# Second feed-forward: each tile's down-projection two up-projections later, gate and convolution of two tiles interleaved

## The edit

TensorE now issues, in the second feed-forward, up-projection n+2 and then down-projection n, over both items in one unrolled sequence of 16 tiles. ScalarE does the ReLU and middle tap of tile n (`front`) and then the sigmoid and the high split of tile n-1 (`open_gate`, `high_gated`); VectorE does the taps of tile n (`convolve`) and then the product and low split of tile n-1 (`gate_and_split`). The copy of the down weights' high part (`high_B`) comes behind `high_gated`. The tap weights have a semaphore pair of their own and are loaded ahead of the down weights. The totals of item 1 are taken by VectorE ahead of tile 0's product. Lines left out are marked with "..."; the removed lines of VectorE and of the loads are not shown.

```diff
+            def load_taps(f, n, par):
+                if n >= 2:
+                    sp.wait_ge(conv_done, n - 1)
+                sp.dma_start(conv_sb[par][:], conv_tiles[f]).then_inc(taps_loaded[par], 16)
...
+            for n in [n for n in range(N2) if n not in (FF2 + 2, FF2 + 3)]:
+                f = n % FF2
+                load_A(f, BASE + n, n % 2, 2)
+                load_taps(f, n, n % 2)
+                load_B(f, BASE + n, n % 2, 2)
...
+            for n in range(N2):
+                tile(BASE + n, n % 2, 2, tail=n + 2 >= N2)
+                if 1 <= n <= SPREAD:
+                    spread_sums(n - 1, B - 1)
...
-                if mlp == 2:
-                    act.wait_ge(rawB_loaded[par], 16 * (g + 1) + 16 * (g + 1 - SECTIONS[B][0] // 2))
-                    act.wait_ge(relu_done, n + 1)
-                    if not (isinstance(n, int) and n == 0):
-                        act.wait_ge(conv_done, n)
-                    for cols in parts:
-                        nc.scalar.activation(conv_mid[:, cols], h_pad[par][:, 1:S + 1][:, cols], ACT.Copy,
-                                             scale=conv_sb[par][:, 1:2]).then_inc(mid_done, 1)
-                    high_B(e, g, par, mlp)
-                if not tail:
-                    high_A(e + 2, g + 1, par)
-                if mlp == 2:
-                    if not (isinstance(n, int) and n == 0):
-                        act.wait_ge(gated_done, 2 * n)
-                    for i, half in enumerate(HALVES):
-                        if i < len(parts):
-                            act.wait_ge(conv_done, n + i + 1)
-                        nc.scalar.activation(gate[:, half], conv_all[:, half], ACT.Sigmoid).then_inc(gate_done, 1)
-                    act.wait_ge(down_done, e - 1)
-                    for i, half in enumerate(HALVES):
-                        act.wait_ge(gated_done, 2 * n + i + 1)
-                        last = nc.scalar.copy(hid_hi[par][:, half], gated[:, half])
-                        last.then_inc(half_hi_done, 1)
...
+            def front(n, halved=False):
+
+                e, par = BASE + n, n % 2
+                act.wait_ge(up_done, e + 1)
+                if n >= 2:
+                    act.wait_ge(gated_done, 2 * n - 2)
+                nc.scalar.activation(halves(h_pad[par][:, 1:S + 1]), hidden, ACT.Relu).then_inc(relu_done, 1)
+                act.wait_ge(taps_loaded[par], 16 * (n // 2 + 1))
+                act.wait_ge(relu_done, n + 1)
+                if n:
+                    act.wait_ge(conv_done, n)
+                for cols in HALVES if halved else (slice(0, S),):
+                    nc.scalar.activation(conv_mid[:, cols], h_pad[par][:, 1:S + 1][:, cols], ACT.Copy,
+                                         scale=conv_sb[par][:, 1:2]).then_inc(mid_done, 1)
+
+            def open_gate(n, halved=False):
+
+                if n:
+                    act.wait_ge(gated_done, 2 * n)
+                for i, half in enumerate(HALVES):
+                    if i == 0 or halved:
+                        act.wait_ge(conv_done, n + i + 1)
+                    nc.scalar.activation(gate[:, half], conv_all[:, half], ACT.Sigmoid).then_inc(gate_done, 1)
+
+            def high_gated(n):
+
+                act.wait_ge(down_done, BASE + n - 1)
+                for i, half in enumerate(HALVES):
+                    act.wait_ge(gated_done, 2 * n + i + 1)
+                    nc.scalar.copy(hid_hi[n % 2][:, half], gated[:, half]).then_inc(half_hi_done, 1)
...
+            for n in range(N2):
+                e, last = BASE + n, n == N2 - 1
+                front(n, halved=last)
+                if n >= 2:
+                    open_gate(n - 1)
+                if n + 2 < N2:
+                    high_A(e + 2, e // 2 + 1, n % 2)
+                if n >= 2:
+                    high_gated(n - 1)
+                if n == FF2 + 1:
+                    take_out(0)
+                if last:
+                    open_gate(n, halved=True)
+                high_B(e, e // 2, n % 2)
+                if n == 0:
+                    open_gate(0)
+                    high_gated(0)
+                if 2 <= n <= 1 + KT // 2:
+                    for j in (2 * n - 4, 2 * n - 3):
+                        high_total(B - 1, j)
+            high_gated(N2 - 1)
+            take_out(B - 1)
...
+            def convolve(n, halved=False):
+
+                par = n % 2
+                for i, cols in enumerate(HALVES if halved else (slice(0, S),)):
+                    dve.wait_ge(mid_done, n + i + 1)
+                    nc.vector.scalar_tensor_tensor(conv_left[:, cols], h_pad[par][:, 0:S][:, cols],
+                                                   conv_sb[par][:, 0:1], conv_mid[:, cols], ALU.mult, ALU.add
+                                                   ).then_inc(dve_chain, 1)
+                    dve.wait_ge(dve_chain, CHAIN2 + n + i + 1)
+                    if i == 0 and n:
+                        dve.wait_ge(gate_done, 2 * n)
+                    nc.vector.scalar_tensor_tensor(conv_all[:, cols], h_pad[par][:, 2:S + 2][:, cols],
+                                                   conv_sb[par][:, 2:3], conv_left[:, cols], ALU.mult, ALU.add
+                                                   ).then_inc(conv_done, 1)
+
+            def gate_and_split(n):
+
+                par, e = n % 2, BASE + n
+                for i, half in enumerate(HALVES):
+                    dve.wait_ge(gate_done, 2 * n + i + 1)
+                    if i == 0:
+                        dve.wait_ge(hid_lo_done, e)
+                    nc.vector.tensor_tensor(gated[:, half], h_pad[par][:, 1:S + 1][:, half], gate[:, half],
+                                            ALU.mult).then_inc(gated_done, 1)
+                dve.wait_ge(down_done, e - 1)
+                for i, half in enumerate(HALVES):
+                    dve.wait_ge(half_hi_done, 2 * n + i + 1)
+                    nc.vector.tensor_tensor(hid_lo[par][:, half], gated[:, half],
+                                            hid_hi[par][:, half].bitcast(F32), ALU.subtract
+                                            ).then_inc((half_lo_done, hid_lo_done)[i], 1)
...
+            for n in range(N2):
+                convolve(n, halved=n == N2 - 1)
+                if n == 0:
+                    total_up(B - 1, BASE)
+                    gate_and_split(0)
+                if n >= 2:
+                    gate_and_split(n - 1)
+                if n == FF2 + 1:
+                    take_out(0)
+            gate_and_split(N2 - 1)
+            take_out(B - 1)
...
-                with pe.Fori(0, tiles // 2 - 1 - ends) as g:
...
-                if ends:
-                    up(NE - 2, 0, b)
-                    down(NE - 3, 1, mlp, tiles=range(2))
-                    up(NE - 1, 1, b)
-                    down(NE - 3, 1, mlp, tiles=range(2, NT))
-                    down(NE - 2, 0, mlp)
...
+            def up2(n):
+                if n == FF2:
+                    pe.wait_ge(total_lo, KT * B)
+                up(BASE + n, n % 2, n // FF2)
+
+            def down2(n, tiles=range(NT)):
+                s = B + n // FF2
+                down(BASE + n, n % 2, 2, first=n % FF2 == 0, before=SECTIONS[s - 1], tiles=tiles,
+                     closing=n % FF2 == FF2 - 1)
+
+            mlp_now[0] = 2
+            up2(1)
+            for n in range(N2 - 4):
+                up2(n + 2)
+                down2(n)
+            up2(N2 - 2)
+            down2(N2 - 4, tiles=range(2))
+            up2(N2 - 1)
+            down2(N2 - 4, tiles=range(2, NT))
+            for n in range(N2 - 3, N2):
+                down2(n)
...
```

More of the change, by code:

```diff
@@ L211, in build @@
         rawB_loaded = pair("rawB_loaded")
+        taps_loaded = pair("taps_loaded")
         wA_hi_done = sem("wA_hi_done")
@@ L272, in build @@
         NE = at
+        BASE = SECTIONS[B][0]
+        N2 = NE - BASE
         HALVES = (slice(0, HALF), slice(HALF, S))
@@ L378, in _ @@
             load_both(1, 1, 1, 1, wait=False)
[L379 to L394, removed]
+            for at, tiles, b, mlp in SECTIONS[:B]:
+                with sp.Fori(0 if at else 1, tiles // 2) as g:
                     for par in range(2):
                         load_both(2 * g + par, at + 2 * g + par, par, mlp)
+            for n in [n for n in range(N2) if n not in (FF2 + 2, FF2 + 3)]:
[4 more added lines that the diff above has]
+                if n == FF2 + 1:
+                    for m in (n + 1, n + 2):
+                        load_A(m % FF2, BASE + m, m % 2, 2)
+                        load_taps(m % FF2, m, m % 2)
+                    store(0)
+                    for m in (n + 1, n + 2):
+                        load_B(m % FF2, BASE + m, m % 2, 2)
             store(B - 1)
@@ L525, in _, with spread_sums @@
             tile(0, 0, 1)
-            for at, tiles, b, mlp in SECTIONS:
-                ends = at + tiles == NE
+            def spread_sums(i, b):
+                for j in (2 * i, 2 * i + 1):
```

(142 more changed lines are left out.)

4 lines of the change are left out of this document (1 added, 3 removed).

## The program it belongs to

```python
def reference(...):                       # B=2, H=8, S=768, D=64; d_model 512
    attn_out = _attn_ref(q, k, v, centroids)      # clustered attention
    x = attn_out.transpose(0, 2, 1, 3).reshape(B, S, H * D)
    x = _moe_ref(x, U, V, w_ch1, w_ch2)           # low-rank token mix, then
                                                  # u + relu(u @ w_ch1) @ w_ch2, d_ff 2048
    # _moe2_ref(x, w_in, conv_w, w_out), d_ff 1024, 3 taps along the sequence:
    h = np.maximum(x @ w_in, 0.0)
    hp = zero-padded h, one row at either end of the sequence
    conv_out = sum(conv_w[k][None, None, :] * hp[:, k:k + S, :] for k in range(3))
    gate = 1.0 / (1.0 + np.exp(-conv_out))
    return h * gate @ w_out
```

## Baseline

| kernel before | |
|---|---|
| median of 3 runs | 711.55 us |
| span of the profiled execution | 709.7 us |
| TensorE matmul busy | 682.8 us (96%) |
| VectorE busy | 376.2 us (53%) |
| ScalarE busy | 360.5 us (51%) |
| GpSimd busy | 286.1 us (40%) |

### One profiled run, no edit

How to read it: one execution, slowest core, us unless ns; L and a number is a source line. 1 busy time by engine, 2 the same in 40 slices (tenths; PEclk the granted TensorE clock), 3 DMA queues, 4 the chain that set the end, 5 groups by cost and what they waited for, 6 DMA issues and landing times. The chain is left out here.

```text
span 709.7 us, 13231 instructions
## 1 busy us (share of the span) xinstructions
PE 682.8 (96%) x4292; PEld 632.1 (89%) x4292; DVE 376.2 (53%) x691; ACT 360.5 (51%) x730; POOL 286.1 (40%) x270
## 2 busy tenths in 40 slices
PE   4999999999999999999999999999999988899997
PEld 3899999999999999999999999999999877788886
DVE  4788888888888886411111113111111487567666
ACT  3788877778887785422222222222222435456544
POOL 6545555444454201132222335742222376433340
PEclk9999999999999999999999999999999999999999
DMA  7654444555443310012221212122122211224212
GB/s 197 170 135 114 115 117 121 139 137 148 113 111 94 100 45 16 30 61 73 70 62 59 59 60 60 59 66 78 63 59 59 60 46 43 60 75 134 60 45 90
DMA packets 36543, 60.43 MB, mean 85 GB/s; under 512 B 8032, under 2 KB 14400, under 8 KB 36512
## 3 DMA queue, kind: packets, MB, share of 16 engines
q1 hardware_dynamic: 36512, 60.04, 30.6%
HBM read 36.53 MB, written 4.62 MB: 58 GB/s over the span
## 5 line engine op out<-in xcount | busy, mean ns | idle before, releaser
L500 POOL TENSOR_TENSOR wA_lo<-rawA,wA_hi 128x512 fp32r<-128x512 f32 x48 | 62.4, 1302 | 277.3 <-ACT wA_hi L626 277.3
L965 DVE SCALAR_TENSOR_TENSOR k_A<-psum,q_A 128x768 fp32r<-128x768 f32 x31 | 29.7, 958 | 217.7 <-ACT q_A L697 217.7
L1129 PE MATMUL psum<-act_hi,wA_hi 128*128 128x384 f32 x384 | 128.6, 335 | 0.0
L1129 PE MATMUL psum<-act_hi,wA_lo 128*128 128x384 f32 x384 | 128.6, 335 | 0.0
L1129 PE MATMUL psum<-act_lo,wA_hi 128*128 128x384 f32 x384 | 128.4, 334 | 0.0
L697 ACT ACTIVATE q_A<-psum 128x768 fp32r<-128x768 f32 x31 | 25.2, 812 | 191.3 <-PE psum L1129 191.3
L837 DVE TENSOR_REDUCE neg_max<-psum 128x1 f32<-128x768 f32 x96 | 91.7, 955 | 35.1 <-PE psum L1067 34.3
L848 DVE TENSOR_TENSOR probs_T_lo<-psum,probs_T_hi 128x384 fp32r<-128x384 f32 x192 | 101.3, 545 | 2.6 <-ACT probs_T_hi L587 2.6
L577 ACT ACTIVATE probs<-psum,neg_max 128x768 f32<-128x768 f32 x96 | 87.8, 914 | 1.2 <-DVE neg_max L837 1.0
L1168 PE MATMUL psum<-k_A,q_B 128*128 128x512 f32 (+1 forms) x256 | 86.8, 339 | 0.0
L1168 PE MATMUL psum<-q_A,q_B 128*128 128x512 f32 (+1 forms) x256 | 86.3, 337 | 0.0
(11 more groups left out here) (117 smaller groups left out, 1347.2 us busy)
## 6 DMA issues: line engine op xcount, KB each, us to landing
rawA<-in_moe_w_ch SPq DMA_DIRECT2D x32, 256.0 KB, 2.8
rawB<-in_moe_w_ch SPq DMA_DIRECT2D x32, 256.0 KB, 2.6
k_A<-qk_hi SPq DMA_DIRECT2D x32, 192.0 KB, 4.1
rawA<-in_moe_w_in SPq DMA_DIRECT2D x16, 256.0 KB, 2.7
rawB<-in_moe_w_out SPq DMA_DIRECT2D x16, 256.0 KB, 2.6
qk_raw<-in_q SPq DMA_DIRECT2D x16, 192.0 KB, 3.2
qk_raw<-in_k SPq DMA_DIRECT2D x16, 192.0 KB, 3.5
v_raw<-in_v SPq DMA_DIRECT2D x16, 192.0 KB, 2.4
```

What stands on the lines that cost most here:

```text
L500: pool.tensor_tensor(wA_lo[par][:], rawA[par][:], wA_hi[par][:].bitcast(F32), ALU.subtract).then_inc(wA_lo_done, 1)
L965: nc.vector.scalar_tensor_tensor(halves(hid_lo[par][:]), hidden, 0.0, halves(hid_hi[par][:].bitcast(F32)), ALU.max, ALU.subtract).then_inc ...
L1129: last = nc.tensor.matmul(o, w[par][:, c, :], a[:, b, c, cols], start=(c == 0 and i == 0), stop=(c == KT - 1 and i == 2))
```

## A guess before measuring

TensorE was taken to bound the second feed-forward, standing still only for the gated tile. 9.5 + 3 + 1.5 - 1.6 = 12.4 us off 711.55 gave 699.2 us, 8 times in 10 between 696 and 704.

## Timing with the edit

New time over old: 1.0075, so slower.

The changed kernel takes 716.29 us (median of 4 runs, 714.93 to 717.49) where the kernel before takes 711.01 us beside it (710.04 to 711.63): ratio 1.0075, 95% interval 1.006 to 1.009. It is slower by 5.3 us; 699.2 us was predicted. The profiled execution took 716.08 us, its span is 714.2 us.

The account below looks back on a forecast made before the run.

Parts of the forecast that it names:

- The waits for the gated tile: Second feed-forward: TensorE's 10.4 us of waits for the tile VectorE splits were to shrink by about 9.5 us.
- The closing: End of the second feed-forward: the closing down-projection starts behind two others and no longer waits, about 1.5 us gained.
- The first tiles: First four tiles, where GpSimd adds the totals and the others slow down: 1 us of waits may stay.
- The clock: Two stretches at granted clock 0.93 and 0.92: with no gaps the dips go, 3 us gained.
- The start: Totals ahead of tile 0's gate, second ReLU behind its split: TensorE's pause grows, 1.6 us lost.
- The way to a slower time: ScalarE's fixed order becomes a loop over 8.2 us: 1.1 us more in 14 tiles, 715 us; chance of slower 0.04.

## Afterwards

### Why the prediction was wrong

A fall of 12.4 us to 699.2 us was predicted. The change made the kernel slower instead, 716.29 against 711.01 us, because the longer look ahead was undone in two places where an engine's fixed order put a late step ahead of a needed one. With tile 12's up weights loaded ahead of the store the kernel took 708.88 us; with tile 14's down weights copied behind the last ReLU and gate it took 711.05 us; with both, 703.82 us. The two moves turn a loss of 5.3 us into a gain of about 7 us.

- **The waits for the gated tile: 9.5 of 10.4 us were to go.** The failed step is the one that added up the durations of a tile's chain, found some 7 us, less than the 8.2 us of one more up- and down-projection, and took that for the whole cycle. It put the waits inside the engines' queues at nothing without a reason. ScalarE's order is: sigmoid, copy of the next up weights, split. Tile 12's up weights stood on the load queue behind the store of the first item's output, whose six issues take 4.40 us. ScalarE waited 5.62 us for them, and TensorE waited 4.19 us for tile 9's split behind their copy; 1.8 of these came from GpSimd, whose low part of the late weights met VectorE's low split (2.79 instead of 1.03 us). Putting the split first, with the load as late as ever, took 707.36 us: the delay passed through ScalarE's order.
- **The closing: 1.5 us gained was predicted, 2.5 us of wait and a dip of the clock came.** It was said that the last down-projection starts behind two others. It does, and doesn't wait; but the one before it does, for 3.63 us against 1.12 us at the close of the kernel before. The first two of the six output blocks of down-projection 12 are issued ahead of the last up-projection and the rest after it, and ScalarE's copy of tile 14's down weights waits for its end (3.16 us) with the last ReLU behind it. With that copy behind the ReLU and the gate the wait was 1.21 us, and with tile 14's gate ahead of the last tile's taps too it was 0.18 us.
- **The first tiles: 1 us left was predicted, 4.3 us were left** (0.92, 1.61, 1.81 us; 7.9 us before). Here the mechanism was named and its size was off. VectorE's tap instruction takes 1.02 us when GpSimd has nothing under way, 1.93 us beside GpSimd's low part of a weight tile and up to 2.57 us beside a total. With those totals made on 8 columns only, the waits vanished and the kernel with both moves fell from 703.82 to 700.01 us. The Trainium skill, in "SBUF — State Buffer", section "SBUF: two separate sides", says that a VectorE instruction with two SBUF inputs and a GpSimd instruction that reads SBUF take a shared port pair in turns, each for its whole instruction. The traces agree that they hold each other up, 1.93 against 1.02 us for the same instruction; that one stands still for all of the other's instruction no run here shows.
- **The clock: 3 us gained was predicted, 2.0 us were lost.** The two dips of before (3.4 us) went, as forecast. Two others came behind the two new waits, at half clock from about 655.8 and 699.7 us (5.4 us).
- **The start: right.** TensorE's pause grew by 1.3 us, from 1.05 to 2.33 us; 1.6 us more was predicted, from 1.3 to 2.9 us. The 1.3 us that was given for the pause before is 1.05 us in the trace. VectorE's totals ahead of tile 0's product are the cause: with the order turned round the pause was 0.99 us. Added to the two moves, and with every tile's up weights loaded one place earlier in place of tile 12's alone, that saved only 0.6 us.
- **The way to a slower time.** The prediction named ScalarE's order, with down weights behind the split and loads behind them, and 715 us, close to what came, but gave it 4 in 100. It was priced as 1.1 us in each of 14 tiles. The steady tiles don't wait: from 610 to 650 us TensorE was busy 39.9 of 40 us at a clock of 1.00. The order bites only where the regular sequence is broken, at the store and at the split-up down-projection. So 715 and 716.29 us lie close by chance.

The look ahead by two tiles paid only with the rest in place. With the loads, the last copy and the start put right and the totals spread over six tiles the kernel took 700.01 us, and with the last gate moved as well 699.13 us, about 11 us below the kernel before; the spreading alone in the kernel before took 711.29 us. That this is the time predicted for the change alone is chance: the sum had neither the spreading nor the start put right, and it had the first tiles' waits at 1 us.

### What to carry to other kernels

When an engine works on two tiles in turn, check for each instruction that the bottleneck waits for what stands ahead of it in that engine's queue, and what that in turn needs: a load, a freed buffer, a finished matmul. Check this where the steady sequence breaks (first tile, store between items, last tile), since the steady state hides it. A look ahead can pay for nothing until such breaks are mended, so find the few long waits of the new trace and move one step at a time before giving the order up.

### What the runs showed of the hardware that was not expected

- **A DMA that waits holds all behind it on its issuing queue.** The load queue waited 2.7 us for the first output block's copy and then took 4.40 us to issue the six blocks, 0.8 us of it in waits for two more copies. The up weights behind them were issued at 647.90 us, where the same load placed ahead of the store was issued at 639.13 us. The Trainium skill, in "DMA: Bandwidth & Descriptors", section "Anatomy of one DMA — SWDGE (gpsimd) path", says that any semaphore wait happens on the issuing sequencer before dispatch; this queue is SyncE's, and its trace agrees, with the later issue gone when the load stood ahead of the store.
- **GpSimd's work stretches VectorE's.** The tap instruction of 128x768 values takes 1.02 us alone, 1.93 us beside one of GpSimd's splits of 128x512 values and up to 2.57 us beside one of its sums of 128x768 values.
- **TensorE's clock fell behind some waits and not behind others of the same size.** Behind 4.19 and 3.63 us it was at half (0.50); in the kernel before behind 2.10 and 2.44 us but not behind 2.89 us; behind the same 2.33 us at the start it stayed at 1.00 in the changed kernel and fell in the profiled run with both moves, which fell once more (0.56 from 602 us) behind 1.81 us, where the changed kernel didn't:

```profile
566.00:568.00 2.00, 1.26 (x7) 1.00 0.00 0
568.00:570.00 2.00, 2.00 (x9) 0.52 0.00 0
570.00:572.00 2.00, 2.00 (x9) 0.62 0.04 1
```

What decides between them stays open. That profiled run is the slowest of its kernel, 705.49 us at a mean clock of 0.995, where the three others took 703.50 to 703.83 us at 1.000. So the dips come in some executions of one kernel and not in others, and they are a likely part of the spread.
